# Moving a quarter of a weight load, and the product that uses it, within the prologue of a fused attention, mixture and MLP kernel

## The chip, the cores and the metric

The kernel runs on one core of one Trainium2 chip. The metric is the device time of one execution in microseconds (us), as the median of several runs. Five engines work side by side, each through its own list of instructions in its own order: PE (matrix products; PEld is its weight load), DVE (vector), ACT (scalar, with the activation functions), POOL (GpSimd), and SP, which here only issues the DMA transfers between HBM and the on-chip memory SBUF. They meet at semaphores. Matrix products are written to the memory PSUM, from which DVE and ACT read.

## The reference

Three blocks follow one another, for B = 8 batches of S = 576 rows.

```
kv  = einsum('bhsd,bhse->bhde', k, v)          # 8 heads of 64
o   = einsum('bhsd,bhde->bhse', q, kv)
x   = o / sqrt(mean(o * o, -1) + 1e-6) * g_norm
# x as (B, S, 512); 4 experts, the two best of each row are weighted
a_e = softmax(causal((x @ wq[e]) @ (x @ wk[e]).T / 8))
y   = sum_e gate_e * (a_e @ (x @ wv[e]) @ wo[e])
# MLP with a gate over the rows
h   = gelu(y @ w_in); u, v = halves of h
out = y + (u * (w_sg @ norm(v) * g_ln + b_sg)) @ w_out
```

Because `wo[e]` stands directly ahead of `w_in`, the kernel forms the product wo times w_in once. It is called w2 here, and it is 256 by 1024 of which the inner dimension, 512, is cut into four quarters of 128 rows of `w_in`.

## The kernel before, in words

All batches go one after another through the same stages, and every engine runs through the same list of units, `PLAN[part]`, doing what is its own in each unit. `part` is a batch, or -1 for the **prologue**, whose list is `FIRST` (lines 78 to 80). The list thus sets the order of work on every engine at once: a unit that stands earlier for PE stands earlier for ACT, DVE and POOL too. No engine overtakes within its own list, and a wait at the head of it holds all that follows. SP has a list of its own, written out in lines 520 to 568.

The units of the prologue are these.

- `woT` 0 and 1: PE turns `wo` (line 1188), DVE writes it as a high and a low part (lines 948, 950).
- `win` c, c = 0 to 3: ACT writes the high part of quarter c of `w_in` from its staging buffer (line 680, after a wait for its DMA), DVE the low part (line 953). PE does nothing in it.
- `w2` c: PE adds the product of quarter c to the sum in the two wide PSUM slots (line 1203). There are 12 matmuls of 512 columns in three passes of four: high by high, low of wo by high, high of wo by low of w_in. The last four wait for DVE's low part (line 1199).
- `kv` 0 to 3: the 40 products of keys and values (80 matmul instructions in the trace, line 1234). The first waits for all four transfers of `load_kv(0)` (line 1224). DVE copies the result to `kvd` at `kv` 3 (line 941).
- `qT` t, t = 0 to 4: PE turns tile t of the queries (line 1179), after its DMA. ACT copies it to SBUF (line 675), which frees its slot.
- `o` t: the query-state product of tile t (line 1249 for tile 0, else 1253), which waits for ACT's copy of `qT` t (line 1243). ACT squares it (line 707), DVE sums the squares (line 977), POOL takes the power -1/2 (lines 613, 614). DVE then scales the tile (`scale_x`, line 863), which frees the slot of `o` t.
- `x` t: PE turns the scaled tile (line 1261), ACT writes its high part (line 711), DVE its low part (line 986), which frees the slot of `x` t.
- `split`: the high parts of the attention weights on ACT (line 687), the low parts on DVE (line 958) and POOL (line 630).

DVE does `scale_x(t)` not in unit `o` t but one unit later: in `o` t+1 after its own sum, and for the last tile in `x` 2 after the low part (lines 979 and 990). For t of 2 and more it waits there first, since the two tile buffers take turns:

```
                    if t >= 2:

                        u.wait_full(dve, part, ("x", t - 2))
                    dve.wait_ge(rms_ready, count(part + 1, NT, t + 1))
```

So `scale_x(2)`, in `o` 3, stands behind PE's `x` 0, and `scale_x(3)`, in `o` 4, behind PE's `x` 1.

The narrow PSUM slots t0 to t3 of the prologue are dealt out by hand in `FIRST_SLOT` (lines 81 to 83). A product into a slot waits until the unit that had the slot before it is drained. The wide slots hold w2 from its first quarter to its last.

SP issues, in this order: `wo`, quarters 0 and 1 of `w_in`, keys and values of batch 0 (four transfers, 2.25 MB), the five query tiles, quarters 2 and 3 of `w_in`, `g_norm`, the attention weights, the gate's, and then, behind a wait for the kv product, the first four tiles of `w_sg`, `w_out` and the small ones; the last tile of `w_sg` waits for `qT` 4 (line 545). Each quarter of `w_in` has a semaphore and a buffer of its own. The first unit of batch 0, `qk` (0, 0), waits for the low part of the attention weights (line 1285) and for `x` 2 (line 1283).

Of the kernel before, what the change touches and what calls it, by code (L numbers as in the profile page):

```python
# [55 lines left out]
def moe_chain(nc, q, k, v, g_norm, w_gate, wq, wk, wv, wo, w_in, g_ln, w_sg, b_sg, w_out, out):  # L56
# [6 lines left out]
    DC = D // P  # L63
# [11 lines left out]

    FIRST = [("woT", 0), ("woT", 1), ("win", 0), ("win", 1), ("w2", 0), ("w2", 1)] + [("kv", c) for c in range(DC)]
    FIRST += [("qT", 0), ("qT", 1), ("qT", 2), ("o", 0), ("qT", 3), ("o", 1), ("qT", 4), ("win", 2), ("o", 2),
              ("o", 3), ("w2", 2), ("x", 0), ("o", 4), ("win", 3), ("x", 1), ("x", 2), ("split", "wqk0"), ("split", "wqk2"), ("split", "wqk1"), ("split", "wqk3"), ("w2", 3), ("x", 3), ("x", 4)]  # L80
    FIRST_SLOT = {("woT", 0): "t0", ("woT", 1): "t1", ("kv", 0): "t3", ("qT", 0): "t0", ("qT", 1): "t1", ("qT", 2): "t2", ("o", 0): "t3", ("qT", 3): "t0",
                  ("o", 1): "t1", ("qT", 4): "t2", ("o", 2): "t0", ("o", 3): "t2", ("x", 0): "t1", ("o", 4): "t3",
                  ("x", 1): "t0", ("x", 2): "t1", ("x", 3): "t2", ("x", 4): "t3"}


    T_UNITS = {t: [4] * t + [2] if t < NT - 1 else [8, 8, 2] for t in range(NT)}
# [66 lines left out]
    QK_NTH = {j: r for r, j in enumerate(j for kind, j in attention(False, False) if kind == "qk")}  # L153
    PLAN = {-1: FIRST, 0: attention(True, False) + MLP + MIX + MIXED_ONE}
    PLAN.update({b: attention(False, False) + MLP + MIX + (MIXED if b % 2 else MIXED_ONE) for b in range(1, B - 1)})
# [29 lines left out]
    def units(part):  # L185
# [4 lines left out]
        def ring(unit, among):  # L190
            if part < 0:
                got.append((unit, FIRST_SLOT[unit]))
                return
# [3 lines left out]
        for kind, j in PLAN[part]:  # L197
# [13 lines left out]
            elif kind == "kv":  # L211
                if j == 0:
                    got.append((("kv", 0), slots_of[("kv", 0)] if part >= 0 else FIRST_SLOT[("kv", 0)]))
            elif kind == "u_half" or (kind, j) == ("u", 0):
# [14 lines left out]
    with ExitStack() as ctx:  # L229
# [240 lines left out]
        def _(sp):  # L470
            def load_kv(b, among="kv"):
                for x, dst, main in ((k, kin, k_main), (v, vin, v_main))[among == "v":1 if among == "k" else 2]:
                    sp.dma_start(dst[PAD:P, 4 * D:NT * D].rearrange("p (h d) -> p h d", h=H),
                                 x[b, :, 0:PAD, :].rearrange("h s d -> s h d")).then_inc(kv_loaded, 16)
                    sp.dma_start(main, x[b, :, PAD:S, :].rearrange("h (p j) d -> p h (j d)", j=4)
                                 ).then_inc(kv_loaded, 16)

            def load_q(b):
                sp.dma_start(qin[PAD:P, 0, :].rearrange("p (h d) -> p h d", h=H),
                             q[b, :, 0:PAD, :].rearrange("h s d -> s h d")).then_inc(q_first[0], 16)  # L480
                for t in range(1, NT):
                    sp.dma_start(qin[:, t, :].rearrange("p (h d) -> p h d", h=H),
                                 q[b, :, P * t - PAD:P * (t + 1) - PAD, :].rearrange("h s d -> s h d")
                                 ).then_inc(q_first[t], 16)
# [30 lines left out]
            def load_win(cs):  # L515
                for c in cs:
                    sp.dma_start(win_st[c], w_in[P * c:P * (c + 1), :]).then_inc(w_loaded[f"win_{c}"], 16)


            sp.dma_start(wo_st, wo.rearrange("(c e) h d -> (e h) c d", e=2)).then_inc(w_loaded["wo"], 16)  # L520
            load_win((0, 1))
            load_kv(0)
            load_q(0)
            load_win((2, 3))
            for a in range(2):
# [46 lines left out]
        def _(pool):  # L572
# [23 lines left out]
            def body(part):  # L596
# [11 lines left out]
                for kind, j in PLAN[part]:  # L608
# [17 lines left out]
                    elif kind == "split" and j in LOW_ON_POOL:  # L626

                        dst, x, _, low_ready = split_w[j]
                        pool.wait_ge(w_hi, PREPARED.index((kind, j)) + 1)
                        nc.gpsimd.tensor_tensor(dst[:, LO, :, :], x, as_f32(dst[:, HI, :, :]), ALU.subtract).then_inc(low_ready, 1)  # L630
                    elif (kind, j) == ("wsgT", NT - 1):

                        u.wait_full(pool, part, (kind, j))
                        nc.gpsimd.memset(vin[0:PAD, 4 * D:NT * D], 0.0).then_inc(vin_padded, 1)
                    elif kind == "wout":

                        pool.wait_ge(w_hi, PREPARED.index((kind, j)) + 1)
                        nc.gpsimd.tensor_tensor(wout_s[:, LO, j, :], wout_st[:, j, :], as_f32(wout_s[:, HI, j, :]),
                                                ALU.subtract).then_inc(wout_lo, 1)
                    elif kind == "norm":  # L640

                        pool.wait_ge(var_ready, count(part, NT, j + 1))
                        then(nc.gpsimd.tensor_tensor(var_eps[:, j:j + 1], bn2[:, j, 1:2], eps_t[:, 0:1], ALU.add))  # L643
                        nc.gpsimd.tensor_tensor(ln_inv[:, j:j + 1], var_eps[:, j:j + 1], neg_half[:, 0:1],
                                                ALU.pow).then_inc(ln_inv_ready, 1)
                    elif kind == "vs" and j < FC - 1:

                        u.wait_drained(pool, part, ("u", j))
                        u.wait_drained(pool, part, ("vs", j))
                        nc.gpsimd.tensor_tensor(gt_tile[j % 2], gt_tile[j % 2], qT_uT[:, j, PAD:SP],  # L650
                                                ALU.mult).then_inc(gated_ready, 1)
# [144 lines left out]
        def _(dve):  # L796
# [4 lines left out]
            def body(part):  # L801
# [131 lines left out]
                for kind, j in PLAN[part]:  # L933
# [17 lines left out]
                    elif kind == "win":  # L951
                        dve.wait_ge(win_hi, j + 1)
                        nc.vector.tensor_tensor(win_split[j][:, LO, :], win_st[j], as_f32(win_split[j][:, HI, :]),
                                                ALU.subtract).then_inc(win_lo, 1)
                    elif kind == "split" and j not in LOW_ON_POOL:
                        dst, x, _, low_ready = split_w[j]
                        dve.wait_ge(w_hi, PREPARED.index(U) + 1)
                        nc.vector.tensor_tensor(dst[:, LO, :, :], x, as_f32(dst[:, HI, :, :]),
# [415 lines left out]
```

## Time and profile before

| | us |
|---|---|
| Median of 3 runs | 812.94 |
| Lowest and highest | 811.65 and 813.12 |
| The profiled execution's own time | 812.82 |
| Its span, first to last instruction | 811.0 |

The profile is of one execution. In its timeline a row gives the start, the length from the first start to the last end, engine, line, operation, output<-inputs, number of partitions and elements, count, and in square brackets the idle time before it with the engine or transfer that ended it. The matmul ends are modelled, so consecutive groups overlap by some tenths of a us, and start-to-start is the better measure of what PE spends. SPq rows are DMA issues.

### The profile page before, as it was taken

The numbers are of one execution on the slowest core, as the hardware profiler recorded it, in microseconds if no ns is written. First come the engines' busy times: TensorE is split into PE (matmuls) and PEld (weight loads), VectorE is DVE, ScalarE is ACT, GpSimd is POOL, SyncE is SP. The second block draws the span as 40 slices with busy tenths as digits, with TensorE's granted clock in tenths as the row PEclk, the third lists the DMA queues.
The fourth block names the chain that finished last, engine by engine and source line by source line (L and its number), as shares of the span: only waits on it lengthen the run. The fifth ranks groups of instructions, "written<-read, shape, count | busy, mean of one in ns | idle before, by whom it ended". The sixth has DMA issues, their size and how long they took to land. (4 is left out here: it accounts for less than half of the span.)

```text
span 811.0 us, 16845 instructions
## 1 busy us (share of the span) xinstructions
PE 791.7 (98%) x6525; PEld 710.8 (88%) x6525; DVE 483.2 (60%) x1406; ACT 401.0 (49%) x957; POOL 163.9 (20%) x207
## 2 busy tenths in 40 slices
PE   7999999999999999999999999999999999998998
PEld 5788989989899898989889898998989989887896
DVE  3878655775437754586545865577543875456740
ACT  2677424673347623576235742467334762356621
POOL 1630332003210134002330033200331013400220
PEclk9999999999999999999999999999999999999999
DMA  9847023030322105040050402313032000200002
GB/s 275 241 128 166 2 49 83 21 98 2 64 62 68 51 1 118 15 118 2 1 113 12 118 2 50 82 21 98 2 64 62 1 2 1 59 14 2 2 1 65
DMA packets 117407, 47.29 MB, mean 58 GB/s; under 512 B 94352, under 2 KB 110736, under 8 KB 117328
## 3 DMA queue, kind: packets, MB, share of 16 engines
q1 hardware_dynamic: 117328, 46.21, 22.7%
q8 instruction: 53, 0.87, 0.5%
q14 instruction: 26, 0.21, 0.1%
HBM read 35.19 MB, written 9.44 MB: 55 GB/s over the span
## 5 line engine op out<-in xcount | busy, mean ns | idle before, releaser
L1093 PE MATMUL t<-big,wqk_s 128*128 128x288 f32 (+2 forms) x768 | 107.6, 299 | 0.1
L1093 PE MATMUL w<-wsgT_s,big 128*128 128x288 f32 x768 | 107.7, 296 | 0.0
L1093 PEld LDWEIGHTS t<-big,wqk_s 128*128 128x128 f32 x768 | 104.2, 191 | 0.6 <-issue 0.5
L1093 PEld LDWEIGHTS w<-wsgT_s,big 128*128 128x128 f32 x768 | 104.2, 189 | 0.0
L1093 PE MATMUL w<-wout_s,big 128*128 128x512 f32 x396 | 99.1, 400 | 0.0
L643 POOL TENSOR_TENSOR var_eps<-bn,eps_t 128x1 f32<-128x1 f32 x40 | 15.3, 383 | 390.4 <-DVE bn L910 389.7
L1093 PEld LDWEIGHTS w<-wout_s,big 128*128 128x128 f32 x396 | 73.0, 189 | 17.1 <-DVE big L922 1.6
L874 DVE CUSTOM_DVE_ANT_0 w<-w,causal 128x64 f32<-128x64 f32 (+4 forms) x160 | 74.3, 517 | 18.3 <-PE w L1125 18.0
L782 ACT ACTIVATE big<-work 128x576 fp32r<-128x576 f32 x32 | 22.0, 687 | 112.8 <-POOL work L650 93.6
L788 ACT ACTIVATE work<-w 128x512 f32<-128x512 f32 x33 | 19.7, 597 | 91.0 <-PE w L1093 91.0
L1093 PE MATMUL t<-w_s,yT 128*128 128x512 f32 x240 | 63.5, 405 | 0.0
L977 DVE TENSOR_REDUCE ss<-staged 128x8 f32<-128x512 f32 (+1 forms) x40 | 25.2, 630 | 62.9 <-ACT staged L707 62.8
L614 POOL TENSOR_TENSOR rms_inv<-ss,neg_half 128x8 f32<-128x8 f32 (+1 forms) x40 | 60.6, 1515 | 3.1
L1050 DVE SCALAR_TENSOR_TENSOR work<-w,gln_c,bias_t 128x576 f32<-128x576 f32 x32 | 26.1, 816 | 57.4 <-PE w L1093 57.4
L740 ACT ACTIVATE probs<-w,neg_max 128x64 f32<-128x64 f32 (+2 forms) x96 | 49.5, 525 | 21.2 <-DVE neg_max L874 20.0
L1125 PE MATMUL w<-big 64*128 64x288 f32 (+4 forms) x576 | 52.7, 313 | 4.0 <-ACT work L757 1.6
L650 POOL TENSOR_TENSOR work<-work,qT_uT 128x576 f32<-128x576 f32 x24 | 40.4, 1685 | 78.8 <-DVE work L1050 78.8
L1093 PEld LDWEIGHTS w<-yT,w_s 128*128 128x128 f32 x384 | 52.9, 189 | 1.4
L1093 PE MATMUL w<-wo_s,yT 128*128 128x512 f32 x198 | 53.6, 406 | 0.4
L1093 PE MATMUL w<-yT,w_s 128*128 128x288 f32 x384 | 53.8, 296 | 0.0
L1093 PE MATMUL t<-wv_s,big 128*128 128x260 f32 x384 | 52.9, 290 | 0.0
L1093 PEld LDWEIGHTS t<-w_s,yT 128*128 128x128 f32 x240 | 42.8, 188 | 10.6 <-issue 2.7
(143 smaller groups left out, 1420.6 us busy)
## 6 DMA issues: line engine op xcount, KB each, us to landing
kin<-in_k_dram SPq DMA_DIRECT2D x8, 1024.0 KB, 6.2
vin<-in_v_dram SPq DMA_DIRECT2D x8, 1024.0 KB, 9.1
out_dram<-work SPq DMA_DIRECT2D x32, 256.0 KB, 2.1
qin<-in_q_dram SPq DMA_DIRECT2D x112, 72.0 KB, 2.4
staged_win<-in_moe_w_in_dram SPq DMA_DIRECT2D x4, 512.0 KB, 6.1
vin<-in_moe_w_sg_dram SPq DMA_DIRECT2D x4, 288.0 KB, 3.9
kin<-in_k_dram SPq DMA_DIRECT2D x8, 128.0 KB, 2.9
vin<-in_v_dram SPq DMA_DIRECT2D x8, 128.0 KB, 7.1
```

Of the source, the lines that this page charges most:

```text
L614: nc.gpsimd.tensor_tensor(rms_inv[:, j, 0:w], ss[:, j, 0:w], neg_half[:, 0:w], ALU.pow).then_inc(rms_ready, 1)
L643: then(nc.gpsimd.tensor_tensor(var_eps[:, j:j + 1], bn2[:, j, 1:2], eps_t[:, 0:1], ALU.add))
L650: nc.gpsimd.tensor_tensor(gt_tile[j % 2], gt_tile[j % 2], qT_uT[:, j, PAD:SP], ALU.mult).then_inc(gated_ready, 1)
L740: exps = nc.scalar.activation(probs_of(j, a), ps[slot][:, o:o + K], ACT.Exp, bias=neg_max[:, j, a:a + 1], scale=-1.0, accum_out=row_sum[:, ...
L782: nc.scalar.activation(big2[:, HI, j, PAD:SP], gt_tile[j % 2], ACT.Copy).then_inc(gT_hi, 1)
L788: give(nc.scalar.activation(out_tile[j % 2], x[:, 0:512], ACT.Copy), ("out", j))
L874: nc.vector.tensor_tensor_reduce(x, x, causal[:, m0:m0 + K], -1.0, -MASKED, ALU.add, ALU.min, neg_max[:, n, a:a + 1]).then_inc(max_ready, 1)
L977: nc.vector.tensor_reduce(ss[:, j, 0:w], sq_tile[:, 0:HD * w].rearrange("p (h d) -> p h d", h=w), AX_X, ALU.add).then_inc(ss_ready, 1)
L1050: give(nc.vector.scalar_tensor_tensor(out=gt_tile[j % 2], in0=src(U)[:, W_LO:W_LO + S], scalar=gln_c[:, j:j + 1], in1=bias_t[:, :], op0=AL ...
L1093: last = nc.tensor.matmul(o, stationary(hs, c), mv(hm, c), start=c == of[0] and p == 0, stop=c == of[-1] and p == len(PASSES) - 1)
L1125: last = nc.tensor.matmul(ps[slot][:, o:o + w], big2[rows, hs, e, P * t:P * (t + 1)], big2[rows, hm, EP + e, kb + k0:kb + k0 + w], start=p ...
```

## The change

SP asks for quarter 1 of `w_in` after the keys and values instead of ahead of them. In the common list, `win` 1 moves from ahead of `kv` 0 to behind `kv` 3, and `w2` 1 from ahead of `kv` 0 to behind `o` 3. The turned queries are drawn apart: `qT` 4 moves from ahead of `o` 2 to behind `win` 2 (and so behind `w2` 1), with `o` 4 directly behind it and `x` 0 behind that, where `x` 0 had stood ahead of `o` 4 and `w2` 2 ahead of both. `w2` 2 now stands between `x` 0 and `x` 1, and `win` 3 between `x` 1 and `x` 2. `FIRST_SLOT` is dealt anew for that order. No instruction is added or removed.

```diff
--- before.py
+++ after.py
@@ -75,12 +75,13 @@
 
 
 
-    FIRST = [("woT", 0), ("woT", 1), ("win", 0), ("win", 1), ("w2", 0), ("w2", 1)] + [("kv", c) for c in range(DC)]
-    FIRST += [("qT", 0), ("qT", 1), ("qT", 2), ("o", 0), ("qT", 3), ("o", 1), ("qT", 4), ("win", 2), ("o", 2),
-              ("o", 3), ("w2", 2), ("x", 0), ("o", 4), ("win", 3), ("x", 1), ("x", 2), ("split", "wqk0"), ("split", "wqk2"), ("split", "wqk1"), ("split", "wqk3"), ("w2", 3), ("x", 3), ("x", 4)]
-    FIRST_SLOT = {("woT", 0): "t0", ("woT", 1): "t1", ("kv", 0): "t3", ("qT", 0): "t0", ("qT", 1): "t1", ("qT", 2): "t2", ("o", 0): "t3", ("qT", 3): "t0",
-                  ("o", 1): "t1", ("qT", 4): "t2", ("o", 2): "t0", ("o", 3): "t2", ("x", 0): "t1", ("o", 4): "t3",
-                  ("x", 1): "t0", ("x", 2): "t1", ("x", 3): "t2", ("x", 4): "t3"}
+    FIRST = [("woT", 0), ("woT", 1), ("win", 0), ("w2", 0)] + [("kv", c) for c in range(DC)]
+    FIRST += [("win", 1), ("qT", 0), ("qT", 1), ("o", 0), ("qT", 2), ("o", 1), ("qT", 3), ("o", 2), ("o", 3), ("w2", 1), ("win", 2),
+              ("qT", 4), ("o", 4), ("x", 0), ("w2", 2), ("x", 1), ("win", 3), ("x", 2),
+              ("split", "wqk0"), ("split", "wqk2"), ("split", "wqk1"), ("split", "wqk3"), ("w2", 3), ("x", 3), ("x", 4)]
+    FIRST_SLOT = {("woT", 0): "t0", ("woT", 1): "t1", ("kv", 0): "t3", ("qT", 0): "t0", ("qT", 1): "t1", ("o", 0): "t2", ("qT", 2): "t0",
+                  ("o", 1): "t1", ("qT", 3): "t3", ("o", 2): "t0", ("o", 3): "t3", ("qT", 4): "t2", ("o", 4): "t1",
+                  ("x", 0): "t2", ("x", 1): "t0", ("x", 2): "t3", ("x", 3): "t2", ("x", 4): "t1"}
 
 
     T_UNITS = {t: [4] * t + [2] if t < NT - 1 else [8, 8, 2] for t in range(NT)}
@@ -518,8 +519,9 @@
 
 
             sp.dma_start(wo_st, wo.rearrange("(c e) h d -> (e h) c d", e=2)).then_inc(w_loaded["wo"], 16)
-            load_win((0, 1))
+            load_win((0,))
             load_kv(0)
+            load_win((1,))
             load_q(0)
             load_win((2, 3))
             for a in range(2):
```

## Rows read from the trace of the kernel before

**Rows 1.** Page, busy time, share of the span, instructions of each engine.
```profile
PE 791.7 (98%) x6525; PEld 710.8 (88%) x6525; DVE 483.2 (60%) x1406; ACT 401.0 (49%) x957; POOL 163.9 (20%) x207
```
**Rows 2.** Timeline of PE, 0 to 75 us.
```profile
14.55 2.55 PE L1234 MATMUL t<-vin,kin 128*64 128x64 f32 x80 [1.04 <-DMA vin<-in_v_dram]
17.03 1.53 PE L1179 MATMUL t<-ident,qin 128*128 128x128 f32 x12
...
21.36 0.66 PE L1179 MATMUL t<-ident,qin 128*128 128x128 f32 x4 [0.73 <-DMA qin<-in_q_dram]
...
26.72 0.38 PE L1261 MATMUL t<-ident,work 128*128 128x128 f32 x2
26.94 1.06 PE L1253 MATMUL t<-kvd,qT_uT 128*128 128x128 f32 x8
28.55 0.63 PE L1261 MATMUL t<-ident,work 128*128 128x128 f32 x4 [0.56 <-DVE work L863]
29.33 0.63 PE L1261 MATMUL t<-ident,work 128*128 128x128 f32 x4 [0.15 <-DVE big L986]
29.72 3.04 PE L1203 MATMUL w<-wout_s,wo_s 128*128 128x512 f32 x12
...
33.57 0.63 PE L1261 MATMUL t<-ident,work 128*128 128x128 f32 x4 [0.38 <-DVE work L863]
34.29 6.87 PE L1093 MATMUL t<-big,wqk_s 128*128 128x288 f32 x48
...
59.61 0.44 PE L1148 MATMUL t<-ident,probs 128*128 128x128 f32 x2 [1.75 <-DVE big L1010]
```
**Rows 3.** Line 1203, 10.6 to 13.4 us: min/median/max ns, first and last start.
```profile
L1203 PE MATMUL w<-wsgT_s,wo_s x13: 388/390/396, 10.4 to 13.1; 128*128 128x512 f32 x13
```
**Rows 4.** Timeline of ACT, 0 to 75 us.
```profile
5.73 1.06 ACT L680 ACTIVATE wsgT_s<-staged_win 128x1024 fp32r<-128x1024 f32 x1 [3.73 <-DMA staged_win<-in_moe_w_in_dram]
7.23 1.06 ACT L680 ACTIVATE wsgT_s<-staged_win 128x1024 fp32r<-128x1024 f32 x1 [0.44 <-DMA staged_win<-in_moe_w_in_dram]
...
22.05 0.60 ACT L675 ACTIVATE qT_uT<-t 128x512 f32<-128x512 f32 x1 [0.79 <-PE t L1179]
```
**Rows 5.** Timeline of SP's queue: issues of query tiles 0, 2 and 3.
```profile
6.88 2.31 SPq L479 DMA_DIRECT2D qin<-in_q_dram  x1
...
10.49 2.63 SPq L482 DMA_DIRECT2D qin<-in_q_dram  x1
...
13.16 1.61 SPq L482 DMA_DIRECT2D qin<-in_q_dram  x1
```
**Rows 6.** DMA view of those three issues: KB, us from issue to landing.
```profile
qin<-in_q_dram SPq DMA_DIRECT2D x1, 128.0 KB, 8.4
...
qin<-in_q_dram SPq DMA_DIRECT2D x1, 256.0 KB, 7.1
...
qin<-in_q_dram SPq DMA_DIRECT2D x1, 256.0 KB, 5.7
```
**Rows 7.** Timeline of DVE, 0 to 75 us and parts of it.
```profile
27.71 0.69 DVE L863 TENSOR_TENSOR work<-t,rms_inv 128x512 f32<-128x512 f32 x1 [0.68 <-POOL rms_inv L614]
28.32 0.87 DVE L986 SCALAR_TENSOR_TENSOR big<-t,gnorm_c,big 128x256 fp32r<-128x256 f32 x2
...
30.29 1.22 DVE L953 TENSOR_TENSOR wout_s<-staged_win,wout_s 128x1024 fp32r<-128x1024 f32 x1
31.43 1.40 DVE L986 SCALAR_TENSOR_TENSOR big<-t,gnorm_c,big 128x512 fp32r<-128x512 f32 x2
...
33.34 0.84 DVE L958 TENSOR_TENSOR wqk_s<-staged_wqk,wqk_s 128x512 fp32r<-128x512 f32 x1
```
**Rows 8.** Windows: PE, PEld, DVE, ACT, POOL busy (x), granted clock, DMA share, GB/s.
```profile
57.00:60.00 3.00, 1.25 (x11) 1.02 (x10) 1.84 (x8) 2.62 (x7) 0.00 (x0) 1.00 1.15 312
...
730.00:731.00 1.00, 0.04 (x1) 0.00 (x0) 0.43 (x2) 1.00 (x5) 0.00 (x0) 1.00 0.00 0
...
732.00:733.00 1.00, 1.00 (x9) 0.81 (x6) 0.63 (x3) 0.00 (x0) 0.00 (x0) 0.63 0.08 16
```

## The prediction

> **What bounds the kernel now.** I read the page first. PE is busy for 791.7 of 811.0 us [rows 1], so no matmul being added or taken, the change can only alter the 19 us in which PE waits, and it touches only the prologue. Then PE's timeline up to 34.29 us, where the first product of batch 0 starts [rows 2]. That start is the point I measure against. Ahead of it PE waits for the values until 14.55 (1.04 us), for the last query tile until 21.36 (0.73), twice for DVE's scaling and once for a slot (0.56, 0.38, 0.15). Last come the rows of DVE [rows 7]. Its low part of the first attention weight runs from 33.34 to 34.18, and PE goes on at 34.29. So at the end of the prologue PE and DVE arrive together. PE has just finished its last turn (33.57), and either of them alone could delay batch 0.
>
> **The change, part by part.** I walk PE from the point where the orders part. The walk rests on start-to-start distances and on hand-overs of this trace.
>
> *The filler leaves.* The 12th matmul of line 1203 starts at 10.4 and the 24th at 13.1, 0.225 us apart [rows 3]. So quarter 0 ends at 10.6. Before, quarter 1 fills PE to 13.3 and the wait for the values is about a microsecond. Now kv stands there. How much sooner do the values land? Quarters 0 and 1 release ACT at 5.73 and 7.23 [rows 4], so 512 KB cost about 1.5 us of the queue, and the values should land at 14.5 - 1.5 = 13.0. PE starts kv at 13.05, after a wait of 2.4 us, and ends it at 15.5 (14.55 to 17.03 is 2.5 us) [rows 2]. The bounds of this term: no earlier landing at all (kv at 14.55) and a landing by 10.6.
>
> *The queries do not come sooner.* The bytes ahead of them are the same, only in another order. Issue plus time to landing gives tile 0 at 15.3, tile 2 at 17.6 and tile 3 at 18.9 [rows 5, 6]. So the early bound of the last term is worth little, because PE, done with kv, would wait for tile 2 anyway. In 15.5 to 17.65 lie tiles 0 and 1 (0.5 us each, twelve turns in 1.53) [rows 2], the first small state product, and waits of about half a microsecond. Moving quarter 1's issue past four transfers costs SP itself nothing, since its next issue still stands behind the same number of bytes. Quarter 1's conversions, 1.06 us on ACT and 1.22 on DVE [rows 4, 7], fall into this stretch, where both engines otherwise wait for PE; without that cover they would hold tile 0's copy by at most that.
>
> *The middle.* From 17.65: tile 2 turned 18.15, product 1 19.2 (about 1.03 us each), tile 3 turned 19.7, products 2 and 3 21.75. Quarter 1's product takes 12 x 0.225 = 2.7 to 2.9 us, I take 2.8: 24.55. Tile 4 has long landed (it released PE at 21.36), so the wait of 0.73 us is gone. Up to here PE has done two more state products than before by that time, and lacks nothing but time.
>
> *A new wait behind tile 4.* The list now puts the product of tile 4 directly behind its turn. The product waits for ACT's copy. ACT begins 0.69 us after the turn's start (22.05 after 21.36) and takes 0.60 [rows 2, 4]. A hand-over to PE is 0.15 (DVE ends 28.40, PE starts 28.55) [rows 2, 7]. So PE turns at 24.55, multiplies from 26.0 to 27.0, and has lost 0.95 us that other products covered before. Bounds: 0.7 to 1.1.
>
> *DVE is held by its own list.* Scaling tile 2 stands in unit o 3 and waits for x 0; scaling tile 3 stands in unit o 4 and waits for x 1. Both x are now late: x 0 at 27.0 (it was 26.72, but with two w2 quarters done, now one), x 1 only behind another quarter's product. Behind the waiting instruction on DVE are queued the low part of quarter 2, the sum of tile 4, and the low parts of x 0 and x 1. PE waits for each of them. DVE is idle until 27.4, then: scale 2 from 27.5 to 28.2, low part of quarter 2 to 29.4. PE starts quarter 2's product at 27.25 and would want the low part at 29.1, after 8 matmuls. It waits 0.3, ends at 30.35, and turns x 1 (0.63 to its end). DVE scales tile 3 from 31.05 to 31.75, and only this frees t3 for x 2, which PE can start at 31.9: 1.15 us lost (29.33 to 29.72 is the cost of one turn to PE, 0.4). Before, the waits at this place were 0.56 and 0.15.
>
> *The end is DVE's.* From scale 3 on, DVE has in its list: scale 0.69, low x 0 0.87, low x 1 0.70, low part of quarter 3 1.22, low x 2 0.70, scale 4 0.69, first attention weight 0.84, each next one starting about 0.08 sooner than the sum says [rows 7]: 5.2 us, from 31.05 to 36.25. PE meanwhile does quarter 3 from 32.3 to 35.3 (a wait of 0.25 for its low part included) and the last two turns to 36.1. Batch 0 starts 0.1 behind DVE, at 36.35, where it started at 34.29: **2.0 us later**, bounds 1.2 to 2.8 from the hand-overs and the spread of 2.7 to 2.9 per quarter.
>
> *Beyond.* ACT and POOL end their prologue by the same shift, and what PE and DVE do after 34.29 hangs on each other, not on a transfer. The one wait of size is 1.75 us ahead of 59.61 [rows 2]. It ends with DVE, whose chain starts from PE's own earlier products, so it shifts and gives nothing back.
>
> The sum: 812.82 (the profiled execution) + 2.0 = 814.8. The median of the runs is 0.1 above that execution, so 814.9. One can tell 0.2%, 1.6 us, from no change, and the forecast is just beyond it.
>
> **The clock.** Can a gap of 2.4 us ahead of kv slow PE itself? Late in the run the granted clock does fall: PE is busy 0.04 us in 730 to 731, after other thin stretches, and at 732 the granted clock is 0.63 of full, on its way from 2.4 to 1.2 GHz. In 57 to 60 PE is busy 1.25 of 3 us and the clock stays at 1.00 [rows 8]. The new stretch lies between: a gap longer than the 1.75 us that cost nothing, shorter than the thin stretch that did. The price from rows: kv's 2.5 us would double, to 18.0, which passes tile 2's landing at 17.65; with the turns behind it slow too, some 1.2 us arrive at the end. The Trainium skill, "TensorE: Matmul & The Clock Gate", section "HAM oscillation", warns of just this, a PE that waits on a DMA and then starts its next work throttled. By that rule the sum would end above 816, by the rows of 57 to 60 it does not.
>
> **Rivals.**
>
> *The clock falls in the gap.* 814.9 + 1.2 = 816.1. For it: rows at 730. Against it: the products before the gap are dense. Chance 0.12.
>
> *The values land no sooner,* so the new place in SP's list does nothing: kv 14.55 to 17.03, then tiles 0, 1 and 2 without a wait, the state product of tile 1 from about 19.1 instead of 18.15. 0.95 us more, 815.9. Against it: the queue is loaded without a break from quarter 0 to the values. Chance 0.08.
>
> *Not slower: the delay is absorbed at the end of the prologue.* Its place is DVE between x 0 and the first attention weight. Were scale 3 and the low parts short enough in PE's shadow for PE alone to set the end, and tile 4's copy handed on at once, the list of waits would be kv 2.4, tile 2 0.5, copy 0.7, x 2 0.5, in all 4.1 against 3.9 before (1.2, 0.75, 0.6, 0.4, 0.6, 0.3, start to start). It decides if PE gets x 1 turned before DVE needs it, that is if quarter 2's product does not stand ahead of it. The code says it does. 813.1. Chance 0.20.
>
> *Faster.* The two waits at the end and the copy's all small, and the landing at 12 or before: -1.5 us or a little more, 811.3. Nothing in the trace supports both together. Chance 0.05.
>
> The forecast itself has 0.55, and its own bounds put a third of that within 0.2%.
>
> **How the numbers follow.** Slower by over 0.2%: 0.38 of the forecast's 0.55, plus 0.12 and 0.08, is 0.58. Within: 0.17 + 0.20 = 0.37. Faster: 0.05. The range reaches from just under the absorbed case, 812.9, to above the clock case, 816.6.
>
> **What would show it right or wrong.** In the profile after: PE idle of 2.3 to 2.5 us ahead of kv, ended by the values at 13.0 to 13.1. A wait of 0.8 to 0.95 ahead of tile 4's product, ended by ACT's copy (line 675). One of 1.0 to 1.2 ahead of x 2, ended by DVE line 863. DVE idle for 3 us or so until x 0, then without a gap from x 1 to line 958. The first product of batch 0 at 36.0 to 36.8. A start before 35.0 says that DVE's chain was not the bound. Granted clock 1.00 from 10 to 20 us; 0.5 there means the clock case. A start at 36.3 with a time of 813 would mean that batch 0 takes the delay up, which I hold to be impossible for want of a wait that is not on the same chain.

## The result and the profile after

The changed kernel takes 818.53 us (median of 6 runs) against 813.03 for the kernel before, measured beside it: ratio 1.0056, 95% interval 1.0043 to 1.0069. It is slower, as forecast, but by 5.5 us and not by 2.0, and 818.5 lies above the range. The profiled execution took 818.54 us, its span is 816.8.

PE's timeline of the changed kernel, where [rows 2] showed the kernel before (lines 1095, 1205, 1236, 1255 and 1263 are 1093, 1203, 1234, 1253 and 1261 of before):

```profile
7.34 4.92 PE L1205 MATMUL w<-wsgT_s,wo_s 128*128 128x512 f32 x12 [0.75 <-ACT wsgT_s L682]
13.40 2.55 PE L1236 MATMUL t<-vin,kin 128*64 128x64 f32 x80 [1.13 <-DMA vin<-in_v_dram]
...
20.26 0.66 PE L1181 MATMUL t<-ident,qin 128*128 128x128 f32 x4 [0.75 <-DMA qin<-in_q_dram]
20.75 2.07 PE L1255 MATMUL t<-kvd,qT_uT 128*128 128x128 f32 x16
22.58 3.02 PE L1205 MATMUL w<-wsgT_s,wo_s 128*128 128x512 f32 x12
25.44 0.60 PE L1181 MATMUL t<-ident,qin 128*128 128x128 f32 x4
26.73 1.16 PE L1255 MATMUL t<-kvd,qT_uT 128*128 128x128 f32 x8 [0.69 <-ACT qT_uT L677]
...
27.86 3.35 PE L1205 MATMUL w<-wout_s,wo_s 128*128 128x512 f32 x12
...
32.52 0.63 PE L1263 MATMUL t<-ident,work 128*128 128x128 f32 x4 [0.88 <-DVE work L865]
33.46 3.00 PE L1205 MATMUL w<-wout_s,wo_s 128*128 128x512 f32 x12 [0.31 <-ACT wout_s L682]
...
37.47 1.82 PE L1095 MATMUL t<-big,wqk_s 128*128 128x288 f32 x12
40.53 5.16 PE L1095 MATMUL t<-big,wqk_s 128*128 128x320 f32 x36 [1.24 <-DVE big L988]
45.53 1.12 PE L1275 MATMUL t<-wv_s,big 128*128 128x260 f32 x8
```

Batch 0 starts at 37.47 instead of 34.29, 3.2 us later. Then a wait of 1.24 us appears between its first two products, which the kernel before did not have: there the four products ran from 34.29 without a break, and the first v product (the L1275 row here) started at 40.99. That makes **4.5 us at the first v product**, and it stays: the wait of 1.75 at 59.61 [rows 2] is one of 1.73 at 64.14. DVE's timeline in the same stretch:

```profile
28.14 0.69 DVE L865 TENSOR_TENSOR work<-t,rms_inv 128x512 f32<-128x512 f32 x1 [3.56 <-PE t L1263]
...
31.69 0.69 DVE L865 TENSOR_TENSOR work<-t,rms_inv 128x512 f32<-128x512 f32 x1 [1.13 <-PE t L1263]
...
36.13 2.94 DVE L960 TENSOR_TENSOR wqk_s<-staged_wqk,wqk_s 128x512 fp32r<-128x512 f32 x2
38.99 1.40 DVE L988 SCALAR_TENSOR_TENSOR big<-t,gnorm_c,big 128x512 fp32r<-128x512 f32 x2
```

DVE waits 3.56 us for x 0 and 1.13 for x 1, then works without a gap. The last row holds the low parts of x 3 and x 4 and ends at 40.39. PE's second product starts 0.14 later. It writes slot t1, and the new table gives t1 to x 4.

The rest of the 5.8 us by which the span is longer (816.8 against 811.0) arises 700 us later. Windows of before and after, columns as in [rows 8]:

```profile
734.00:736.00 2.00, 2.00 (x11) 2.00 (x10) 0.01 (x1) 0.45 (x2) 0.00 (x0) 0.58 0.00 0
736.00:738.00 2.00, 1.90 (x16) 1.66 (x14) 0.73 (x2) 1.46 (x6) 0.00 (x0) 1.00 0.00 0
```

```profile
736.00:738.00 2.00, 1.58 (x8) 1.28 (x9) 0.69 (x3) 0.07 (x1) 0.00 (x0) 0.50 0.03 8
738.00:740.00 2.00, 2.00 (x10) 2.00 (x10) 0.63 (x4) 0.00 (x0) 0.00 (x0) 0.50 0.00 0
740.00:742.00 2.00, 2.00 (x11) 2.00 (x10) 0.46 (x1) 1.20 (x4) 0.00 (x0) 0.51 0.00 0
```

In the last batch PE goes through its thin stretch, and afterwards the granted clock is at 1.2 GHz, for about 3.4 us in the profile of before and about 6.8 in that of after. The transposes that follow start at 737.08 before and at 742.79 after, 5.71 apart, where the v products of that batch (717.67 and 722.45) were 4.78 apart. So 0.93 us of the gap between the two profiles is clock. Such a difference also lies between executions of one kernel: of 18 runs of the kernel before, measured beside the first experiments, ten with a mean clock of 0.996 had a mean span of 812.5 and four with 0.998 one of 811.6. At 0.998 the changed kernel has 815.9 (two runs), which is 4.3 us more than those four and 4.9 more than the profiled 811.0, itself at 0.998. The median of the kernel before was 813.0 beside the result and 813.5 to 814.2 beside the experiments, and the interval of the ratio runs from 3.5 to 5.6 us, so the 5.5 between the medians is at its upper end. The step from 4.54 to 4.78 in between I can't place.

### The profile page after: what moved, and what is told of

The parts are those of the page before. It is cut to its first block and busy times, and to the rows that moved or that the text cites. A ratio compares the mean times of both kernels' runs of the same rounds, so it can differ in the third digit from the quotient of the medians.

```text
span 816.8 us, 16846 instructions
## 1 busy us (share of the span) xinstructions
PE 794.4 (97%) x6525; PEld 712.2 (87%) x6525; DVE 484.0 (59%) x1406; ACT 401.6 (49%) x957; POOL 163.9 (20%) x207
## 5 line engine op out<-in xcount | busy, mean ns | idle before, releaser
L1012 DVE SCALAR_TENSOR_TENSOR big<-t,big 128x288 fp32r<-128x288 f32 (+2 forms) x88 | 29.9, 371 | 37.7 <-ACT big L726 37.5
```

The source lines that it names most:

```text
L1012: last = nc.vector.scalar_tensor_tensor(out=big2[:, LO, m, o:o + hi - lo], in0=ps[u.slot(part, U)][:, lo:hi], scalar=HD ** -0.5 if m < EP ...
```

## The experiments

In this section "start" is the start of batch 0's first product (34.29 before, 37.47 after) and "v" that of its first v product (40.99 and 45.53). Ratios are to the kernel before, run beside each experiment. The expectations count the runs in the order in which they were made: their second run is 3 here, their fourth 5, their seventh 10 and their eighth 11.

**1. The slot taken back.** The changed kernel, with two slots of batch 0 exchanged (in `SLOT_FIRST`):

```diff
-("qk", (EP, 1)): "t2", ("qk", (1, 1)): "t0"}
+("qk", (EP, 1)): "t2", ("qk", (1, 1)): "t0",
+("qk", (EP, 0)): "t3", ("qk", (EP + 1, 0)): "t1"}
```

> The changed kernel with two PSUM slots of batch 0 exchanged: the second qk product writes t3 and the fourth t1, so that the second no longer needs the slot of x 4. Theory (slot): the 1.24 us that PE waits ahead of the second qk product is the wait for x 4's low part on DVE, because the new slot table gives x 4 the slot t1. It goes, and the first v product starts at 44.3 instead of 45.5; time 1.2 us under the changed kernel. Rival (DVE late in any case): the second qk product also needs DVE's low part of the second attention weight, which ended at 39.07; if that wait or one on the fourth product takes its place, the v product starts at 45.2 or later and the time stays within 0.3 us.

```profile
37.35 6.85 PE L1096 MATMUL t<-big,wqk_s 128*128 128x288 f32 x48
44.04 1.12 PE L1276 MATMUL t<-wv_s,big 128*128 128x260 f32 x8
```

The 48 matmuls run without a break, v is 1.5 us sooner, and no wait takes the place of the old one. The slot theory holds, by the profile; the ratio, 1.0040 (1.0023 to 1.0058) instead of 1.0056, is too coarse to tell the two apart.

**2. The slot's cost put into the kernel before.** The same exchange there.

> The kernel before with the cost of the slot alone: the two qk slots of batch 0 exchanged, so that the second qk product writes t3, the slot of x 4, as in the change it wrote the slot of x 4. Theory (slot): DVE's low part of x 4 ends at 37.2 in the kernel before, while PE gets to the second qk product at 35.9, so a wait of 1.2 to 1.4 us appears there, and the first v product moves from 41.0 to 42.3. Rival: the wait belongs to the changed kernel's late DVE alone; here it is under 0.4 us.

```profile
34.24 1.82 PE L1094 MATMUL t<-big,wqk_s 128*128 128x288 f32 x12
37.30 5.16 PE L1094 MATMUL t<-big,wqk_s 128*128 128x320 f32 x36 [1.24 <-DVE big L987]
42.30 1.12 PE L1274 MATMUL t<-wv_s,big 128*128 128x260 f32 x8
```

The same 1.24 us, v 1.3 later, although DVE is on time here. The price is the slot's alone. The timing, 1.0009 (0.9995 to 1.0024), cannot tell 1.3 us from nothing; the profile can.

**3. The loads put back.** The changed kernel's list, with quarter 1 asked for ahead of keys and values.

```diff
-            load_win((0,))
+            load_win((0, 1))
             load_kv(0)
-            load_win((1,))
```

> The changed kernel's list and slots, but with quarter 1 of w_in asked for ahead of keys and values as before. Theory (list): the values land at 14.5 instead of 13.4, but query tile 3 lands near 18.9 instead of 20.2, which is what PE waits for; batch 0 starts within 0.7 us of 37.5 and the time is 816.9 to 819, because the loss lies in the order of the list. Rival (loads): the order of the loads is what costs, batch 0 starts at 35.5 or sooner and the time falls by 2 us or more.

```profile
12.00:15.00 3.00, 0.12 (x1) 0.00 (x0) 0.00 (x0) 0.00 (x0) 0.00 (x0) 0.97 1.18 305
15.00:16.00 1.00, 0.92 (x18) 0.93 (x20) 0.00 (x0) 0.00 (x0) 0.00 (x0) 0.50 1.34 217
...
L1235 PE MATMUL t<-vin,kin x80: 222/314/368, 15.1 to 18.8; 128*64 128x64 f32 x80
```

Start at 39.57, ratio 1.0074 (1.0059 to 1.0090): neither expectation, it gets worse. PE is idle for 2.96 us ahead of kv, the granted clock falls to 1.2 GHz at 15, and kv takes 3.98 us instead of 2.55. With the new list the new order of the loads is the better one, and the clock rival of the prediction is real: it came here, with a gap of 2.96 us, and not in the changed kernel, with 1.13.

**4. Only quarter 1 moved, its product behind o 1.** The list and slots of before (`FIRST`), the loads of the change:

```diff
-("win", 0), ("win", 1), ("w2", 0), ("w2", 1)] + [("kv", c) ...
+("win", 0), ("w2", 0)] + [("kv", c) ...
-[("qT", 0), ("qT", 1), ("qT", 2), ("o", 0), ("qT", 3), ("o", 1), ("qT", 4), ...
+[("win", 1), ("qT", 0), ("qT", 1), ("qT", 2), ("o", 0), ("qT", 3), ("o", 1), ("w2", 1), ("qT", 4), ...
```

> The list and slots of before, with only quarter 1 moved: its load behind keys and values, its conversion behind kv, its product behind o 1, ahead of the turn of query tile 4. Theory (list): moving the product alone costs little, since it fills the wait for tile 4 (0.7 us) and gives up the cover of the wait for the values (1.2 us more): batch 0 starts at 34.3 to 35.8, no wait of 1.2 us at the second qk product, time 813 to 815. Rival (moving the product is what costs): batch 0 starts at 36.5 or later and the time is 816 or more.

```profile
13.13 2.55 PE L1235 MATMUL t<-vin,kin 128*64 128x64 f32 x80 [0.84 <-DMA vin<-in_v_dram]
...
19.93 0.66 PE L1180 MATMUL t<-ident,qin 128*128 128x128 f32 x4 [0.91 <-DMA qin<-in_q_dram]
...
21.24 3.00 PE L1204 MATMUL w<-wsgT_s,wo_s 128*128 128x512 f32 x12
...
29.24 0.38 PE L1262 MATMUL t<-ident,work 128*128 128x128 f32 x2
...
36.80 6.85 PE L1094 MATMUL t<-big,wqk_s 128*128 128x288 f32 x48
```

Start at 36.80, 2.5 us late, ratio 1.0033 (1.0023 to 1.0043). The rival holds, and my estimate of 0 to 1.5 fell: **with the list of before, moving quarter 1's load and product is itself most of the loss.** kv starts 1.4 us sooner (13.13 against 14.55), but from there to x 0 it takes 16.1 us instead of 12.2: 2.8 are the product, and 1.0 are longer waits for the query tiles (0.20, 0.65 and 0.91 instead of 0.73). From x 0 to the start this run takes as long as the kernel before, 7.56 against 7.57 us; all of the 2.5 arises ahead of x 0.

**5. Its product behind o 3.** As 4, with `("w2", 1)` ahead of `("w2", 2)`.

> As the run before, but with quarter 1's product behind o 3 as the change has it, directly ahead of quarter 2's, and the turn of tile 4 still ahead of o 2. Theory (list): the two quarters in a row hold x 0 back from 26.7 to about 28.5, DVE waits for it to scale tile 2, and from there the chain of DVE runs as late; batch 0 starts at 35.5 to 36.5, time 814.5 to 816. Rival (only tile 4's place and the slots matter): batch 0 starts within 0.5 us of the run before.

```profile
37.02 6.85 PE L1094 MATMUL t<-big,wqk_s 128*128 128x288 f32 x48 [0.53 <-issue]
```

Start at 37.02, v at 43.71, ratio 1.0043 (1.0028 to 1.0058). It lies within 0.5 of run 4, as the rival said; the start is later than the theory's range. Where in the queries' stretch the product stands hardly matters. From here to run 1 (37.35) the new order of tile 4 and x 0 adds only 0.3.

**6. Quarter 1 behind the query tiles.** Run 1 with `load_win((1, 2, 3))` behind `load_q(0)`.

> The changed kernel with the slots exchanged (as in the first run), and quarter 1 of w_in asked for behind the query tiles instead of ahead of them. Theory (queries): PE waits for the queries because 512 KB stand ahead of them with nothing to fill the time; without it tile 3 lands by 18.9 instead of 20.2, quarter 1 still comes before PE asks for it at 21.5, and batch 0 starts at 36.2 to 36.6 instead of 37.35. Rival (filler): the queries' time does not matter, because what PE gains there it waits for at quarter 1 or at its conversion; batch 0 starts at 37.0 or later.

```profile
21.27 1.06 ACT L682 ACTIVATE wsgT_s<-staged_win 128x1024 fp32r<-128x1024 f32 x1 [14.16 <-DMA staged_win<-in_moe_w_in_dram]
...
22.96 1.12 PE L1251 MATMUL t<-kvd,qT_uT 128*64 128x128 f32 x8 [5.71 <-ACT qT_uT L677]
```

Start at 44.30, ratio 1.0118 (1.0097 to 1.0140), a miss of my own making: `win` 1 stands ahead of the query tiles in the common list, so ACT waits for the late quarter while tiles 0 and 1 lie turned. Behind PE's wait of 5.71 us the clock is low as well (granted clock 0.50 from 22 to 27 us): the first state product takes 1.12 us, where it took 0.66 in the changed kernel. It tells nothing of the queries' landing.

**7. The same with the conversion out of the way.** Run 5 with quarter 1 asked for behind the queries, and `win` 1 and 2 just ahead of `o` 3.

> The fourth run (list of before, quarter 1's product behind o 3) with quarter 1 of w_in asked for behind the query tiles, and its conversion moved to just ahead of o 3, so that ACT is not held by it. Theory (nothing to fill the time): PE has only the queries to do between kv and quarter 1; with them landing 1.5 us sooner it has turned and multiplied tiles 0 to 3 by 21.7 and waits for quarter 1's high part until 22.4 (ACT, 1.06 us behind a landing at 21.3); batch 0 starts at 35.3 to 36.3 instead of 37.02, still more than 1 us behind the kernel before. Rival (the 512 KB ahead of the queries are the whole loss): batch 0 starts by 34.8.

```profile
17.95 0.65 PE L1179 MATMUL t<-ident,qin 128*128 128x128 f32 x4
...
20.24 0.66 PE L1179 MATMUL t<-ident,qin 128*128 128x128 f32 x4 [0.74 <-DMA qin<-in_q_dram]
...
23.51 2.97 PE L1203 MATMUL w<-wsgT_s,wo_s 128*128 128x512 f32 x12 [0.71 <-ACT wsgT_s L680]
...
36.62 6.86 PE L1093 MATMUL t<-big,wqk_s 128*128 128x288 f32 x48 [0.53 <-issue]
```

Start at 36.62, 0.4 sooner than run 5, ratio 1.0038 (1.0023 to 1.0053). Tile 3 is turned without a wait at 17.95, tile 4 releases PE at 20.24 (21.57 in run 5), and PE then waits 0.71 for quarter 1's conversion, until 23.51. So the bytes ahead of the queries are not the loss; what is gained on them is waited for at quarter 1. The start missed the theory's range by 0.3.

**8. The product left out of the changed kernel** (run 1 without the 12 matmuls, so w2 lacks a quarter; in `body` of PE):

```diff
+                    elif kind == "w2" and j == 1:
+                        pass
                     elif kind == "w2":
```

> The first run (changed kernel, slots exchanged) without the 12 matmuls of quarter 1's product, so w2 lacks that quarter; loads, conversions and all else stay. Theory (the product has lost its cover): behind o 3 it costs PE its full 2.8 us and everything behind it waits; batch 0 starts at 34.4 to 34.9 instead of 37.35. Rival (DVE's list sets the tail whatever PE does): the start moves by less than 1.5 us, 35.9 or later.

```profile
25.28 1.16 PE L1258 MATMUL t<-kvd,qT_uT 128*128 128x128 f32 x8 [2.08 <-ACT qT_uT L678]
...
36.03 6.84 PE L1096 MATMUL t<-big,wqk_s 128*128 128x288 f32 x48
```

```profile
23.69 1.05 ACT L683 ACTIVATE wout_s<-staged_win 128x1024 fp32r<-128x1024 f32 x1
24.64 0.59 ACT L678 ACTIVATE qT_uT<-t 128x512 f32<-128x512 f32 x1
```

Start at 36.03, only 1.3 us sooner (kv started 0.4 later in this execution). The start is the rival's, but for another reason than DVE's list: PE now turns tile 4 at 22.61 and waits 2.08 us for ACT, whose list has the squares of tiles 2 and 3 and quarter 2's conversion ahead of the copy. Of the product's 2.8 us half is on the path, the other half covers ACT.

**9. The product left out of the kernel before.** The same edit.

> The kernel before without the same 12 matmuls. Theory (there the product lies in the shadow of the values' landing): kv cannot start before 14.5 in any case, so the product costs nothing there; batch 0 starts at 34.0 to 34.4 as before, or, if the gap of 3 to 4 us ahead of kv makes the granted clock fall to 0.5 as in the second run, up to 0.8 later, with less work. Rival (the product costs PE its 2.8 us in either place): batch 0 starts at 32.5 or sooner.

```profile
14.81 4.10 PE L1236 MATMUL t<-vin,kin 128*64 128x64 f32 x80 [2.70 <-DMA vin<-in_v_dram]
...
35.06 6.84 PE L1093 MATMUL t<-big,wqk_s 128*128 128x288 f32 x48
```

```profile
16.00:18.00 2.00, 2.00 (x43) 2.00 (x42) 0.00 (x0) 0.00 (x0) 0.00 (x0) 0.50 1.35 217
```

With 12 matmuls fewer the start is 0.8 us **later**, and the ratio 1.0019 (1.0009 to 1.0029). With both quarters asked for ahead of them the values released PE at 14.55 to 15.08 in all six profiles, so the product took nothing there; and without it the gap is followed by the low clock, and kv takes 4.1 us. This is the clearest reading of the whole study: ahead of kv the product costs nothing, and its absence even loses 0.8 us; behind o 3 it costs 1.3 us, or 1.7 with run 8's later kv allowed for.

**10. The list repaired, loads as changed:**

```diff
-("o", 3), ("w2", 1), ("win", 2),
-("qT", 4), ("o", 4), ("x", 0), ("w2", 2), ("x", 1), ("win", 3), ("x", 2),
+("o", 3), ("x", 0), ("w2", 1), ("win", 2),
+("qT", 4), ("win", 3), ("o", 4), ("w2", 2), ("x", 1), ("x", 2),
...
+("qT", 4): "t1", ("o", 4): "t2", ("x", 0): "t2", ("x", 1): "t0", ("x", 2): "t1", ("x", 3): "t3", ("x", 4): "t2"}
```

> The changed kernel's loads with the list and slots repaired: x 0 directly behind o 3 and ahead of quarter 1's product, the conversion of quarter 3 ahead of o 4, and slots such that x 2 does not need scale 3 and the second qk product does not need x 4. Theory (DVE is held by its list): DVE's wait of 3.6 us for x 0, PE's wait of 0.9 ahead of x 2 and of 0.3 ahead of quarter 3 go, batch 0 starts at 35.2 to 35.8 instead of 37.35. Rival (the fill at the front is all that counts, the tail is in PE's shadow): 36.6 or later.

```profile
22.25 0.38 PE L1263 MATMUL t<-ident,work 128*128 128x128 f32 x2
...
30.25 1.03 PE L1263 MATMUL t<-ident,work 128*128 128x128 f32 x8
...
34.68 6.75 PE L1095 MATMUL t<-big,wqk_s 128*128 128x288 f32 x48
```

Start at 34.68, earlier even than the theory said, v at 41.27. x 1 and x 2 follow each other without a wait, and so do the last two. The ratio is 1.0008 (0.9994 to 1.0022). DVE's wait of 3.56 for x 0 and PE's of 0.88 and 0.31 are gone (one of 1.64 for x 1 is left on DVE), so 2.7 of the 3.2 us come back although the product stays behind o 3. The order of x 0, ACT's conversion of quarter 3 and the slots were changed together, so their shares are open, and DVE's list is shown only as one of the three. Against run 5 it also bounds what the move itself costs: 2.7 us in the list of before, but in a list made for it 0.4 at the start and 0.3 at v.

**11 and 12. The kernel before with the same idea.** Run 11 puts `o` 2, `win` 2 and `o` 3 ahead of `qT` 4, `x` 0 ahead of `w2` 2, and `win` 3 and `o` 4 behind it; run 12 also draws `qT` 2 and 3 behind `o` 0 and 1, puts `x` 0 ahead of `qT` 4 and has `win` 3 behind `o` 4. Both have new slots.

> The kernel before (its loads, quarter 1's product ahead of kv) with the same repair of the list: o 2 and o 3 ahead of query tile 4, the conversion of quarter 2 ahead of o 3, that of quarter 3 ahead of o 4, x 0 ahead of quarter 2's product and o 4 behind it. Theory: the wait of 0.73 us for tile 4 goes, and the waits of 0.56, 0.15, 0.38 and 0.33 at the turns go or halve; batch 0 starts at 32.7 to 33.5 instead of 34.29, and the time is 1 to 1.6 us under the kernel before. Rival: the chain of squares, sums and powers of tile 4 sets the end in any order, 34.0 or later.

> The kernel before with its loads and quarters 0 and 1 ahead of kv, but the tail in the order that worked in the seventh run: products of tiles 0 to 3 and x 0 ahead of tile 4's turn, quarter 2's product behind it, o 4, x 1, x 2, quarter 3, with slots such that x 0 takes o 0's, x 2 takes x 0's, and qk takes the slots of x 1, x 2, x 3, x 4 in that order. Theory (DVE's list sets the end of the prologue): PE is ahead of DVE from x 0 on; batch 0 starts at 33.3 to 33.8 instead of 34.29, with DVE busy from 24 us on; the time is 0.5 to 1 us lower, at the edge of what can be told. Rival: the chain of squares and powers holds DVE as in the eighth run; 34.1 or later and the same time.

```profile
24.87 0.41 PE L1261 MATMUL t<-ident,work 128*128 128x128 f32 x2 [1.65 <-DVE work L863]
...
34.27 6.86 PE L1093 MATMUL t<-big,wqk_s 128*128 128x288 f32 x48
```

```profile
25.10 0.63 PE L1180 MATMUL t<-ident,qin 128*128 128x128 f32 x4 [1.63 <-DVE work L864]
...
35.69 6.84 PE L1094 MATMUL t<-big,wqk_s 128*128 128x288 f32 x48 [0.53 <-issue]
```

Run 11 (row of x 0) starts batch 0 at 34.27, ratio 1.0006 (0.9990 to 1.0022); run 12 (row of tile 4's turn) at 35.69, ratio 1.0016 (1.0004 to 1.0027). In both I gave a unit slot t1, which DVE frees by scaling tile 1 at 24.7 to 25. The wait for tile 4's landing became a wait for a slot. Both starts are as late as the rivals said, but the reason that the rivals give, tile 4's chain of squares and powers, was not tested. Neither beats the kernel before, and no version here does.

## Why the prediction was wrong

The direction was right, by my main mechanism in part; the size was less than half. The step that failed first is "Beyond": the walk ended at batch 0's first product and put everything behind it at nothing, without looking at who takes the slots next. The runs showed 1.3 us there. The second is the landing of the query tiles, held to be unchanged, which with what follows it added 1.1 us to the start (37.47 against 36.35). Step by step:

- **The slot across the boundary**, 1.3 us, was missed. I noted that the slots were dealt anew and checked the waits inside the prologue, but not which unit of batch 0 comes next in each slot. The table has x 4 in t1, and `SLOT` has the second qk product there. Runs 1 and 2 show the price from both sides. This is the largest single term, and the two tables alone would have given it.
- **"The queries do not come sooner"** gave tile 3 at 18.9. It releases PE at 20.26 in the changed kernel, after 0.75 us of waiting, while tile 4 comes sooner. The walk had its turn at 19.2 and is 1.06 us off there, 0.83 at quarter 1's product and 0.64 when DVE scales tile 3. Equal bytes ahead did not give the same landing of each tile: SP asked for tile 3 sooner (12.59 against 13.16), but it took 7.6 us to land instead of 5.7. Run 7 ties this to quarter 1's place ahead of the queries; what delays this one tile was not found.
- **The wait ahead of kv** came out at 1.13, not 2.4. The values land as worked out (13.4 with the 0.4 by which the execution was late), but the first quarter's 12 matmuls end at 12.3, not 10.6. The start hides this, since kv starts when the values land, and with a wait of 1.13 us the clock stayed up. That quarter 0 ended at 10.6 was chance of the one profile I had: with both quarters ahead of kv their 24 matmuls took 6.57 us there and 7.00, 7.37 and 7.73 in runs 2, 11 and 12.
- **A new wait behind tile 4** was forecast at 0.95: 25.44 to 26.73 less one turn is 0.8. Right, within its bounds of 0.7 to 1.1.
- **DVE is held by its own list**: idle until x 0 forecast at about 3, measured 3.56; x 2's wait 1.15 forecast, 31.05 to 32.52 less one turn is 1.1; then no gap up to line 960. Right; that this list, and not ACT's or the slots, decides the tail is not shown by run 10 alone.
- **"The end is DVE's"** was half right. DVE's first attention weight took 1.24 us where it had taken 0.84, and ends at 37.37, 0.1 ahead of batch 0. But PE, which waited 0.31 us more for quarter 3's high part on ACT, ends its last turns only at 37.34. Either would have held batch 0, and from scale 3 to there 0.5 us was added to the 0.64. Why the attention weight took longer was not tested.
- **"Beyond": nothing is given back** was right, and nothing being added was not: 1.3 of the slot as above, and 0.93 of clock in the profiled pair. At equal mean clock the two kernels are 4.3 to 4.9 us apart, which fits the 4.5 at v.
- **"The change can only alter the 19 us in which PE waits"** failed too: with the same 6525 instructions PE is busy for 794.4 us after and 791.7 before. Quarter 0's matmuls took 4.92 us instead of 3.7, and 0.93 is the late stretch of low clock.

DVE's row for the two attention weights, durations in ns (min/median/max), first and last start in us:

```profile
L960 DVE TENSOR_TENSOR wqk_s<-staged_wqk,wqk_s x2: 1241/1508/1774, 36.1 to 37.3; 128x512 fp32r<-128x512 f32 x2
```

In a sum, for the profiled pair: 2.06 forecast, 1.12 more at the start (0.64 from tile 3 on, 0.48 at the end), 1.36 between the start and v, nearly all of it the slot's wait of 1.24, 0.24 unplaced and 0.93 of clock, in all 5.71.

By another cut, that of the runs: moving quarter 1's load and product 2.7 at the start (run 5), the order of tile 4 and x 0 another 0.3, the slots 1.3 to 1.5, in all the 4.5 at v. The forecast had the first of these only by halves: the walk counted the product's 2.8 us and kv's earlier start, and then looked for the loss in new waits. Runs 4, 8 and 9 show one thing behind it: work was taken out of a stretch in which PE had to wait for HBM anyway. How much of it comes back hangs on the list that follows, as run 10 shows.

## What to carry to other kernels

Before filler is moved, ask what would be lost if it were deleted where it stands: if nothing, another place can only cost as much or more. When slots or buffers are dealt anew in one phase, check the first user of each in the next phase. In a list common to all engines, a unit moved for PE moves ACT's and DVE's waits too; here, slots that DVE frees late undid two attempts to use the time (runs 11 and 12).

## What the runs showed of the hardware

The profile's granted clock is not enough at its start. In the changed kernel it reads 1.00 for 7 to 12 us, while the 12 matmuls of 512 columns took 4.92 us, 0.41 each, which is the lower level, 1.2 GHz; in the kernel before, such matmuls were 0.225 us apart from 10.4 us on [rows 3]:

```profile
7.00:12.00 5.00, 4.66 (x12) 3.62 (x12) 2.61 (x4) 0.20 (x1) 0.00 (x0) 1.00 1.12 321
...
L1205 PE MATMUL w<-wsgT_s,wo_s x12: 390/628/767, 7.3 to 11.9; 128*128 128x512 f32 x12
```

And gaps of 2.7 and 2.96 us ahead of kv, behind quarter 0's 12 matmuls, were each followed by 1.2 GHz in kv (runs 9 and 3). The clock had risen before these gaps: most of the 12 ran at the low rate, but the shortest took 0.39 us, as all do in [rows 3]. The gaps of 0.8 to 1.7 us in the eight other profiles with only quarter 0 ahead of kv were followed by full clock. The Trainium skill, "TensorE: Matmul & The Clock Gate", section "HAM oscillation", describes a PE that waits on a DMA and starts its next work throttled; these two runs agree, with 4.1 and 3.98 us for work of 2.55.
